# Sink scores by group, q and k turned in three chunks, early matmuls on a constant, and the first expert's split on two engines

### What does this kernel compute?

```python
keep = is_sink | in_window                    # pos < 4, or 0 <= i - j < 128
a = softmax(where(keep, q @ k.T / sqrt(D), -1e9))
x = (a @ v), heads side by side               # 1536 tokens x 512
...
noisy = x @ w_gate + log1p(exp(x @ w_noise)) * noise
top2 of 8 experts per token, weights by softmax of the two
out[mask] += top2_w * (relu(x[mask] @ w1[e]) @ w2[e])        # w1 512x1024, w2 1024x512
...
h = x @ w_in; out = (h * sigmoid(h)) @ w_out  # 512x2048, 2048x512
```

### Which lines change?

The products with the sink keys are made by group: at each attend, the four products of two query blocks and two heads for the group three iterations on, straight from kT, and VectorE adds their mask with two small additions in normalise. The separate tiles of sink keys and the second `comb` tile go. q and k are turned in three chunks of four blocks, one in each iteration. TensorE runs 24 products on a tile of ones before its first transpose. V's second load is issued ahead of the second pair of q and k. GpSimd no longer touches the first expert: w1 comes in four loads and is measured at iterations 9, 12, 15 and 18, its high parts are made by ScalarE at the end of the loop and its low parts by VectorE; w2 is measured in four places up to the first slot and split there. ScalarE takes every other gate tile's copy from VectorE.

```diff
-        FIRST_W1 = 15
+        WARM = 24
+        W1_AT = [9, 12, 15, 18]
+        CHUNKS = [[(0, 0), (0, 1), (0, 2), (0, 3)], [(0, 4), (0, 5), (1, 0), (1, 1)], [(1, 2), (1, 3), (1, 4), (1, 5)]]
...
# SyncE
             load_pair(0)
             load_v(0)
+            load_v(1)
             load_pair(1)
-            load_v(1)
...
-            sp.wait_ge(v_lo, 5)
-            sp.dma_start(stage_v[0], w1_v[0, :, :, :]).then_inc(staged[0], 16)
-            sp.wait_ge(v_lo, PAIRS - 1)
-            sp.dma_start(stage_v[1], w2_v[0, :, :, :]).then_inc(staged[1], 16)
+            for kind, n, split, ahead in ((0, 0, 1, 5), (0, 1, 2, 6), (0, 2, 3, 7), (0, 3, 5, 0), (1, 0, 6, 0), (1, 1, 7, 0),
+                                          (1, 2, 7, 0), (1, 3, 7, 0)):
+                sp.wait_ge(v_lo, split)
+                load_first(kind, n)
+                if ahead:
+                    load_pair(ahead)
# GpSimd
             for k in range(ALL - 1):
                 probs_low(k + 1)
-                for _ in range(2 if k < GROUPS else 1):
-                    if pieces:
-                        split_v(*pieces.pop(0))
-            for n in range(PARTS):
-                last = low_first(0, n)
-            last.then_inc(w_lo[0], 1)
-            for n in range(2):
-                last = low_first(1, n)
-            last.then_inc(w2_low, 1)
+                if k < len(pieces):
+                    split_v(*pieces[k])
# TensorE
-            def score_sinks(p):
-                pe.wait_ge(k_sinks_ready, p + 1)
-                for i in range(NI):
-                    last = pe.matmul(SINK_ps[:, i, :], qT[p % 2][:, i * P:(i + 1) * P], k_sinks[p % 2][:], start=True, stop=True)
-                last.then_inc(sinks_scored, 1)
+            def sink_products(dst, p, blocks):
+                for i in blocks:
+                    for t in range(2):
+                        h = slice(D * t, D * t + D)
+                        last = product(dst[t][:, i - blocks[0], :], p, h, slice(i * P, (i + 1) * P), slice(0, SINKS))
+                return last
...
@@ attend
+                if n + GROUPS < ALL:
+                    sink_products(SINK_ps, (n + GROUPS) // GROUPS, [2 * g, 2 * g + 1])
...
+            warm = ones[:].bitcast(F16)
+            pe.wait_ge(ones_ready, 1)
+            for n in range(WARM):
+                pe.matmul(SO_ps[:, 1, 0:2 * P], warm[:, 0:P], warm, start=True, stop=True)
             pe.wait_ge(ident_ready, 1)
...
             for k in range(ALL):
                 if k + GROUPS < ALL:
                     score(k + GROUPS)
-                for p, c in chunks_ahead(k):
-                    turn_chunk(p, c)
+                if k // GROUPS + 2 < PAIRS:
+                    turn_chunk(k // GROUPS + 2, k % GROUPS)
                 attend(k)
-                if k % GROUPS == 0 and k + GROUPS < ALL:
-                    score_sinks(k // GROUPS + 1)
                 if k + 1 < ALL:
                     turn_probs(k + 1)
             pe.wait_ge(x_ready, ALL)
-            turn_tops(3).then_inc(top_turned, 1)
...
             turn_split(XT_ps[0], rows[0]).then_inc(turned, 1)
+            turn_tops(3).then_inc(top_turned, 1)
+            spread_powers(3).then_inc(powers_spread, 1)
             up_slot(0, 0, expert_of(pe, 0), True)
# ScalarE
             for k in range(ALL):
+                copy_sinks(k)
                 if k + 1 < ALL:
                     exps(k + 1)
-                copy_sinks(k)
                 if k + GROUPS < ALL:
                     copy_own(k + GROUPS)
...
-                if k == ALL - 2:
-                    split_hi(0, 0, w1_first)
+                if k >= ALL - 3:
+                    split_hi_part(0, 0, w1_first, k - (ALL - 3))
+            split_hi_part(0, 0, w1_first, PARTS - 1)
...
+            def gate_tile(m, r):
+                split_x(m, r)
+                t = RING * m + r
+                if r % 2 == 0 and not (isinstance(t, int) and t == 0):
+                    copy_gate(*((m, r - 1) if r else (m - 1, RING - 1)))
...
             copy_xT(0, 0)
+            split_hi(1, 0, w2_first)
             hidden(0, 0)
# VectorE
@@ merge
-                if g == 0:
-                    dve.wait_ge(sinks_scored, p + 1)
-                    if n:
-                        dve.wait_ge(sinks_copied, n - 1)
-                    dve.tensor_tensor(both[:, :, :, P:W], SINK_ps.rearrange("p i (t s) -> p t i s", t=2), sink_add[:], ALU.add)
@@ normalise
+                if n + GROUPS < ALL:
+                    for t in range(2):
+                        dve.tensor_tensor(comb[:, t, 2 * g:2 * g + 2, P:W], SINK_ps[t], sink_add[:, t, 2 * g:2 * g + 2, :], ALU.add)
...
-                if k > ALL - 3:
-                    measure_first(1, k - (ALL - 2))
+                if k >= ALL - 2:
+                    split_lo(0, 0, 0, [k - (ALL - 2)])
             normalise(ALL - 1)
-            for n in range(2, PARTS):
-                measure_first(1, n)
-            send_tops(3, w_part[:, 0, :], w_part[:, 1, :])
+            measure_first(1, 0)
...
-                if not isinstance(t, int) or t >= 1:
-                    copy_gate(*((m, r - 1) if r else (m - 1, RING - 1)))
+                if r % 2 == 1:
+                    copy_gate(m, r - 1)
...
-            scale_first(1)
+            split_lo(0, 0, 0, range(2, PARTS))
             dve.wait_ge(softplus_ready, 2)
...
             dve.tensor_copy(slot_token[:, 0:COLS], TOKEN_ps).then_inc(tokens_ready, 1)
-            split_lo(1, 0, 0, range(2, 3))
+            measure_first(1, 1)
+            measure_first(1, 2)
...
-            dve.wait_ge(w2_low, 1)
-            split_lo(1, 0, 0, range(3, PARTS))
+            measure_first(1, 3)
+            send_tops(3, w_part[:, 0, :], w_part[:, 1, :])
+            dve.wait_ge(top_turned, 2)
+            powers_of_row()
+            dve.wait_ge(powers_spread, 2)
+            scale_first(1)
+            split_lo(1, 0, 0)
             slot(0, 0)
```

More of the change, by code:

```diff
@@ L120, in build @@
         qT, kT = [carve(S), spare[0]], [carve(S), spare[1]]
-        k_sinks = [sb(f"k_sinks{n}", [P, 2 * SINKS], F32) for n in range(2)]
         probs = [carve(4 * W).rearrange("p (h w) -> p h w", h=4) for _ in range(2)]
-        comb0 = sb("comb", [P, 2, NI, W], F32)
+        comb = sb("comb", [P, 2, NI, W], F32)
         v_abs = sb("v_abs", [P, 4], F32)
@@ L231, in build @@
         x2 = sb("x2", [P, DM], F32)
-        gate_h = [comb[0].rearrange("p t i w -> p (t i w)")[:, n * 4 * P:(n + 1) * 4 * P] for n in range(2)]
+        gate_h = [comb[:].rearrange("p t i w -> p (t i w)")[:, n * 4 * P:(n + 1) * 4 * P] for n in range(2)]
         act_h = [own_p[:].rearrange("p a b -> p (a b)"), prev_p[:].rearrange("p a b -> p (a b)")]
@@ L244, in build @@
         TOP_ps, POW_ps = O_ps_bank[0:2, 0:P], O_ps_bank[:, 400:402]
-        TURN_ps = SO_ps[:, 0, 0:S // 2]
-        SINK_ps = SO_ps[:, 1, 0:NI * 2 * SINKS].rearrange("p (i n) -> p i n", i=NI)
-        ST_ps = SO_ps[0:8 * SINKS, 1, 3 * P:3 * P + P // 2].bitcast(F16)
+        SINK_ps = [bank[:, 404:404 + 2 * SINKS].rearrange("p (ii s) -> p ii s", ii=2) for bank in (O_ps_bank[:], SO_ps[:, 1])]
+        FIRST_SINK_ps = [bank[:, 404:404 + NI * SINKS].rearrange("p (i s) -> p i s", i=NI) for bank in (O_ps_bank[:], SO_ps[:, 1])]
+        ST_ps = SO_ps[0:8 * SINKS, 0, 0:P // 2].bitcast(F16)
         G_ps = PT_ps[:].rearrange("p a b -> p (a b)")[:, 0:NT * 2 * E].rearrange("p (t e) -> p t e", e=2 * E)
@@ L275, in build @@
         xh_ready, xl_ready, xs_stored = sem("xh_ready"), sem("xl_ready"), [sem(f"xs_stored{n}") for n in range(RING)]
-        xg_turned, xg_copied, gated = sem("xg_turned"), sem("xg_copied"), sem("gated")
+        xg_turned, xg_copied, gated = sem("xg_turned"), [sem(f"xg_copied{n}") for n in range(2)], sem("gated")
         z_ready, softplus_ready = sem("z_ready"), sem("softplus_ready")
@@ L374, in build, with turn_bank @@
         ALL = PAIRS * GROUPS
-        FIRST_W1 = 15
[L376 to L385, removed]
+        WARM = 24
+        W1_AT = [9, 12, 15, 18]
+        TURN_AT, SPREAD_AT = [3, W1_AT[-1] + 1], [4, W1_AT[-1] + 2]
+        CHUNKS = [[(0, 0), (0, 1), (0, 2), (0, 3)], [(0, 4), (0, 5), (1, 0), (1, 1)], [(1, 2), (1, 3), (1, 4), (1, 5)]]
+        def turn_bank(p, c):
+            bank = [[S_ps[1][:, 0], S_ps[1][:, 1], SO_ps[:, 0]], [PT_ps[:].rearrange("p a b -> p (a b)"), SO_ps[:, 0],
+                    PT_ps[:].rearrange("p a b -> p (a b)")]][p][c] if p < 2 else SO_ps[:, 0]
+            return bank.rearrange("p (n j) -> p n j", j=P)
         @block.sync
@@ L413, in _, with load_first @@
                          y_pair[0][:, 0:1, :].to_broadcast([P, SLOTS - USED, DM])).then_inc(ys_cleared, 16)
-            for p in range(3, PAIRS):
-                load_pair(p)
-            sp.wait_ge(v0_lo, 1)
-            sp.wait_ge(v_lo, 5)
-            sp.dma_start(stage_v[0], w1_v[0, :, :, :]).then_inc(staged[0], 16)
-            sp.wait_ge(v_lo, PAIRS - 1)
```

(116 more changed lines are left out.)

54 lines of the change are left out of this document (21 added, 33 removed).

### What does the profiler show before the change?

One profiled execution on the slowest core, in us unless ns is written; L12 is line 12 of the kernel. 1 busy time (PEld: TensorE's weight loads), 2 busy tenths in 40 slices (PEclk: granted clock), 3 DMA queues, 4 the chain that ended last, 5 costly groups with the idle time before them and its releaser, 6 DMA issues.

```text
span 819.0 us, 21965 instructions
## 1 busy us (share of the span) xinstructions
PE 715.2 (87%) x8046; PEld 528.9 (65%) x8047; DVE 516.3 (63%) x889; ACT 333.9 (41%) x576; POOL 189.1 (23%) x233
## 2 busy tenths in 40 slices
PE   5787988570599999999999999929999999999998
PEld 4555666360577676777777777527677766777775
DVE  5488668899457784858576678557767653333332
ACT  2567655532234444344444443433353532222221
POOL 1477663745210111020202010132121100000000
PEclk9799778555699999999999999959999999999999
DMA  9922302051424644352617164534110100000001
GB/s 186 220 62 56 116 28 103 14 184 62 154 62 143 226 140 165 120 187 67 229 43 251 51 213 148 190 92 158 50 51 26 51 2 2 14 26 26 26 26 40
DMA packets 69054, 82.05 MB, mean 100 GB/s; under 512 B 42576, under 2 KB 42576, under 8 KB 69008
## 3 DMA queue, kind: packets, MB, share of 16 engines
q1 hardware_dynamic: 57680, 59.51, 23.6%
q0 software_dynamic: 4400, 14.42, 6.2%
q10 hardware_dynamic: 6928, 7.49, 2.6%
HBM read 65.95 MB, written 15.47 MB: 99 GB/s over the span
## 4 chain that ended last, share of the span: by engine, by line
PE 45%; DVE 23%; ACT 11%; issue 8%; DMA 5%; DVEq 4%; ACTq 3%; POOL 1%; SPq 0%; POOLq 0%
DVE w_abs L1297 6%; PE S_ps L792 3%; PE S_ps L793 3%; PE S_ps L794 3%; ACT w_ring L969 3%; DMA y_sorted<-y_sb 3%; PE SO_ps L792 3%; PE SO_ps L793 3%; PE SO_ps L794 3%; PE PT_ps L805 3%; PE PT_ps L807 3%; PE PT_ps L806 3%; PE O_ps L806 3%; PE O_ps L807 3%; PE O_ps L805 3%
## 5 line engine op out<-in xcount | busy, mean ns | idle before, releaser
L792 PE MATMUL S_ps<-xT,w_ring 128*128 128x128 f16 x832 | 145.2, 223 | 3.7 <-DVE xT L1589 2.1
L792 PE MATMUL SO_ps<-xT,w_ring 128*128 128x128 f16 x832 | 142.1, 220 | 4.4 <-ACT xT L1057 2.0
L793 PE MATMUL S_ps<-xT,w_ring 128*128 128x128 f16 x832 | 145.1, 222 | 0.0
L794 PE MATMUL S_ps<-xT,w_ring 128*128 128x128 f16 x832 | 145.0, 222 | 0.0
L793 PE MATMUL SO_ps<-xT,w_ring 128*128 128x128 f16 x832 | 142.0, 220 | 0.0
L794 PE MATMUL SO_ps<-xT,w_ring 128*128 128x128 f16 x832 | 142.0, 220 | 0.0
L969 ACT ACTIVATE w_ring<-stages,w_scale 128x1024 f32 (+1 forms) x80 | 85.4, 1136 | 98.8 <-DVE w_scale L1311 63.8
L1326 DVE SCALAR_TENSOR_TENSOR w_ring<-stages,w_scale,w_ring 128x1024 f32 (+1 forms) x74 | 90.3, 1279 | 4.8 <-ACT w_ring L969 3.7
L1297 DVE TENSOR_REDUCE w_abs<-stages 128x1 f32<-128x4096 f32 x18 | 79.5, 4418 | 17.7 <-issue 17.7
L792 PEld LDWEIGHTS S_ps<-xT,w_ring 128*128 128x128 f16 x832 | 83.0, 100 | 8.5 <-issue 3.5
L792 PEld LDWEIGHTS SO_ps<-xT,w_ring 128*128 128x128 f16 x832 | 81.9, 98 | 8.7 <-issue 4.9
(11 more groups left out here) (268 smaller groups left out, 1310.1 us busy)
## 6 DMA issues: line engine op xcount, KB each, us to landing
stages<-in_moe_w SPq DMA_DIRECT2D x16, 2048.0 KB
y_sorted<-y_sb ACTq DMA_DIRECT2D x28, 256.0 KB, 6.7
stages<-in_moe_w_in SPq DMA_DIRECT2D x2, 2048.0 KB
stages<-in_moe_w_out SPq DMA_DIRECT2D x2, 2048.0 KB
x2T<-in_q SPq DMA_DIRECT2D x16, 192.0 KB, 3.7
x2T<-in_k SPq DMA_DIRECT2D x16, 192.0 KB, 3.6
stages<-in_v SPq DMA_DIRECT2D x16, 192.0 KB, 4.4
x_split<-x2T SPq DMA_DIRECT2D x12, 256.0 KB, 2.0
```

Source lines behind the costliest of these rows:

```text
L792: pe.matmul(h, w_hi_c, xT[parity][:, c, :], start=(c == 0), stop=False)
L793: pe.matmul(h, w_hi_c, xT[parity][:, DC + c, :], start=False, stop=False)
L794: last = pe.matmul(h, w1_v2[:, ring, 1, c, f * P:(f + 1) * P], xT[parity][:, c, :], start=False, stop=(c == DC - 1))
```

### What were the times without the change?

| what | value |
|---|---|
| time, median of 3 | 822.48 us (816.87 to 827.03) |
| profiled execution, its own time | 820.79 us |
| its span | 819.0 us |
| mean granted TensorE clock | 0.919 of full |
| busy in the span: PE, DVE, ACT, POOL | 715.2, 516.3, 333.9, 189.1 us |

### What happened to the run time?

Change in run time: -1.2%.

The changed kernel takes 809.6 us (median of 20 runs, 807.35 to 826.52) where the kernel before takes 821.37 us (median of 20). The ratio is 0.9877, with a 95% interval of 0.9842 to 0.9911: faster by 1.2%, within the 2%. The ratios here are estimated from the fast executions alone, without the few slow ones, and are not quotients of the medians. The profiled execution took 808.52 us, with a span of 806.8 us and a mean granted clock of 0.920.

A forecast was written before the change was run, and what follows sets the result against it. A ring of TensorE, ScalarE and VectorE binds up to 158 us, VectorE to 212 us, then some 600 us of unchanged TensorE work. Terms 7 + 6 + 8 - 2 = 19 us give 803 us, range 790 to 818 us.

The forecast's parts named there:

- The loop, forecast to give 7 us: Attention loop: spread sink products, one chunk an iteration, small VectorE additions and a clock that stays up longer give 7 us.
- half a microsecond a pair for the sink products and one for the chunks: Loop: spreading the twelve sink products gives back 0.5 us a pair; no wait between two chunks gives 1 us a pair.
- some of it from a clock that stays up: Loop: part of the expected 7 us comes from a clock that stays up longer; no separate size given.
- The start, forecast to give 6 us by the early products and the earlier V: Before the loop, where twelve sink products took twice their later time: early products and earlier V give 6 us.
- GpSimd's silence, forecast to give 8 us: VectorE operations slowed while GpSimd worked on the first expert: five or six stretches go, 1.4 to 1.8 us each, 8 us.
- moving copies to ScalarE adds nothing much: Gate: TensorE at half clock is nearly as slow as VectorE, so moving copies to ScalarE adds nothing much.
- w2's late scale, forecast to cost 2 us: Before the first expert slot: w2's scale now stands ahead of it and delays it by about 2 us.
- The other side, a clock that stays down for 829 us: Loop: all pairs run as the slow one, some five more at 3.5 us each; with the additions about 829 us.

### Why the prediction came near, and where it failed

The forecast was 803 us in a range of 790 to 818 us, with a chance of 0.58 for more than 2%. Measured were 809.6 us, a ratio of 0.9877 (0.9842 to 0.9911): in the range, but 1.2% and not 2.3%.

**The main cause of the gain is that two blocks of work on TensorE no longer fall into the same iteration of the attention loop.** Before, the first iteration of each pair of heads held two chunks of q and k to turn, with a wait for ScalarE's copy between them, and the twelve sink products of the next pair. With both put back in block form, and ScalarE's order as before, the loop took 121.7 us and the kernel 823.05 us (ratio 1.0018, 0.9992 to 1.0043): the whole gain was gone, though all the rest of the change stood. With the old order and only the chunks together the kernel took 810.03 us, with the old order and only the sink products in a block 811.18 us. So in this order neither block is the cause alone. (In ScalarE's new order the chunks together already cost 15.5 us of the loop, since their copy then stands behind exponentials that wait for TensorE.) In the loop, in the old order, they cost 2.8 and 5.5 us singly and 14.4 us together, over a loop of 107.3 us with the old order and both spread. The rest of the change brought nothing in sum: what the silence of GpSimd gave in the routing (4.4 us) was lost again in the gate, ahead of the first product and behind it (0.5, 1.8 and 2.2 us).

**The loop, forecast to give 7 us.** It gave 9.2 us. The forecast took back half a microsecond a pair for the sink products and one for the chunks, as if they were independent, and "some of it from a clock that stays up" had no price. The larger part goes with the clock. In the kernel before, the same iteration of a pair took 5.8 us twice at a granted clock of 1.00, and 8.3 and 9.6 us at 0.50: these two cost 6.3 us over the full-clock price (8.3 + 9.6 - 2 x 5.8), and in the changed kernel the iteration took 4.1 to 4.6 us. With both blocks put back, three iterations took 8.8 to 9.1 us at 0.69 to 0.72, where with either block alone they took 5.2 to 6.1 us at 0.82 to 1.00. So the long iterations and the low clock come together where both blocks do. Which of the two makes the other is not isolated. The forecast did not see that ScalarE's new order, copying the sinks ahead of the exponentials, closes a ring: exponentials, GpSimd's low parts, the turn, and the exponentials again, 4.5 us an iteration. With the old order alone the loop took 107.3 and not 111.6 us in the trace; the median, 810.26 us, does not show it.

**The start, forecast to give 6 us by the early products and the earlier V.** It gave 3.2 us, and for another reason. Twelve sink products at half speed near 13 us were read as a start that early work would cure. The early work did cure it: the first scores took 0.89 us with the 24 early products and 1.62 us without. But TensorE then stood until 18.00 us for a load of q, and without them until 18.05 us, so the time went into the wait. The first group came at 33.8 us with them and at 33.4 us without. From the chain of waits of the changed kernel, the last load ahead of the first group:

```profile
24.82 4.55 DMA x2T<-in_q
```

It lands at 29.37 us, and TensorE turns it from 29.42 us.

With both blocks put back the first group came at 37.0 us, as before, with the early products and the new order of loads still there. So what this stage gained belongs to the main cause, and the term for the early products had the wrong wait: the loads ended last, not TensorE.

**GpSimd's silence, forecast to give 8 us.** The mechanism was right and the size near. Where GpSimd was given six pairs of idle operations of the former shape, the gate grew by 4.7 us, the routing by 4.0 us, and the kernel by 7.7 us to 817.31 us. That was measured beside the gate's new ring, so that it fits 8 us so well is partly luck. The Trainium skill, in "SBUF — State Buffer", section "Who interferes with whom", says that a VectorE instruction with two inputs in SBUF contends with a GpSimd one that reads SBUF, and calls the contention an exclusive lock. The trace agrees for GpSimd's two-input subtraction: VectorE's operation of 0.26 us took 2.17 us and ended with it. It does not agree for the whole of GpSimd's one-input scaling, as told below.

**The step that failed is the gate: "moving copies to ScalarE adds nothing much".** It was argued that TensorE at half clock was nearly as slow as VectorE there. It cost 5.7 us. With the copies on VectorE again, and GpSimd silent, the gate took 18.5 us and not 24.2 us; that kernel also left out the early products, which act only before 18 us. TensorE was busy for 14.3 of the 18.5 us at a granted clock of 0.73, and for 16.6 of the 24.2 us at 0.50. So the half clock was no fixed limit of the stage. How the 5.7 us divide between the ring and the clock no run separates. ScalarE's copy of one tile, waiting for TensorE's turn, stood ahead of its split of the next but one tile, on which VectorE and then TensorE wait: 1.82 us a tile. That is why the stage shows +0.5 us where a gain of about 5 us was due, and it is most of the gap between forecast and measurement (809.6 - 803 = 6.6 us). The other misses, +2.2 us in the loop, -2.8 us at the start and -2.2 us in the last stages, partly cancel, and this is luck.

**w2's late scale, forecast to cost 2 us.** The first product came 1.8 us later after the tokens, as forecast. The chain of waits of the changed kernel runs through VectorE's late measuring of w2 there (2.27 and 1.23 us), where before it ran through the gather of the tokens; no run put this step back alone. A further 2.2 us came in the expert slots and behind. They were absent (606.9 us) in the kernel with the gate copies on VectorE and without the early products; no run says which of the two it was.

**The other side, a clock that stays down for 829 us,** did not occur: from 34 to 140 us the granted clock was 0.89, and 0.83 before. But it was near. With two chunks in one iteration and ScalarE's new order the clock was 0.77 over the same stretch, the loop took 127.1 us and the kernel 824.16 us.

### What carries over to other kernels?

In a loop where several in-order engines wait for one another, look at the single iterations: blocks of work that recur every few rounds cost most where they fall into the same round, and what one of them costs alone says little of both. Before moving a copy to the idler engine, ask what stands behind it in that engine's order, and who waits for that: ScalarE had been busy for 6.5 of 20 us in the gate, and still lengthened it by 5.7 us once VectorE and TensorE had to wait for its turn. Work given to GpSimd beside a VectorE that ends last has a price in VectorE's time: 7.7 us for 31 us of it here. And before making the first products faster, look at what ends the wait behind them: here it was a load.

### What did the runs show of the hardware?

A two-input GpSimd subtraction of 128x1024 holds up a VectorE operation until it has ended. In the kernel before, VectorE's two-input split at 165.27 us took 2.16 us instead of 0.74 us, while GpSimd subtracted from 164.76 to 166.89 us; it ended 0.54 us after the subtraction.

GpSimd's one-input scaling of the same size held VectorE up only near its own beginning. The split at 164.01 us took its usual 0.74 us, though GpSimd was scaling from 161.39 to 164.68 us. A small two-input operation that began 0.16 us after another scaling took 1.05 us, and in the changed kernel, with GpSimd idle, 0.26 us. It ended 1.2 us after the scaling had begun, and two more of its size did the same where GpSimd was given idle work (173.36 + 0.83 after 172.97, and 178.71 + 1.05 after 178.54). GpSimd in the kernel before, then the small operation of VectorE before and after:

```profile
161.39 3.29 POOL L516 TENSOR_SCALAR stages<-stages,w_scale 128x1024 f32<-128x1024 f32 x1
...
190.36 2.84 POOL L516 TENSOR_SCALAR stages<-stages,w_scale 128x1024 f32<-128x1024 f32 x1
```

```profile
190.52 1.05 DVE L1440 TENSOR_TENSOR member<-chosen 128x96 f16<-128x96 f32 x1
```

```profile
176.91 0.26 DVE L1445 TENSOR_TENSOR member<-chosen 128x96 f16<-128x96 f32 x1
```

24 early products on a constant made TensorE's first scores nearly twice as fast (0.89 and 1.62 us for eight), and the first result came no earlier (33.8 and 33.4 us), since loads ended last. In the first 20 us the recorded granted clock can't be read as the speed of the products: with 1.00 on record, twelve sink products took 2.66 us at 13 us and 1.32 us at 54 us.
